# Values' products moved from the middle of the odd up-product to behind it, with the other engines' orders changed to match

## The edit

The values' products come behind the whole odd up-product. Outside tile 0, ScalarE and VectorE bend the odd chunk ahead of the next unit's exponentials and ahead of normalising; ScalarE splits `x_hi` behind the odd `g_hi` and the next unit's `hi_unit`. GpSimd does `pt` and the even `g_lo` first, then the next unit's values, queries and keys, the odd `g_lo`, and `x_lo` last.

```diff
--- before.py
+++ after.py
@@ -787,19 +787,18 @@
                     x_at = pool.snap(parity(t + 1) * (KT * TOK))
                 for c in range(HEADS):
                     u = (t + 1) * HEADS + c
-                    more = attention == 2 or c < HEADS - 2
-                    if more:
+                    lo_pt(u, c % 2)
+                    lo_g(t, 2 * c)
+                    if attention == 2 or c < HEADS - 2:
+                        pool.wait_ge(g_lo_done, t * CH1 + 2 * c + 1)
                         lo_v(u + 2, c + 2)
                         pool.wait_ge(v_lo_done, pv_count(u + 2))
                         lo_q(u + 2, c + 2)
                         pool.wait_ge(q_lo_done, kq_count(u + 2))
-                    lo_pt(u, c % 2)
-                    lo_g(t, 2 * c)
-                    if more:
                         lo_k(u + 2, c + 2)
+                    lo_g(t, 2 * c + 1)
                     if c % 2:
                         lo_x(u, c, x_at)
-                    lo_g(t, 2 * c + 1)
 
             pool.wait_ge(w_lo_done, W1_UNITS)
             nc.gpsimd.memset(pt_turned[:, :, :], 0.0).then_inc(turned_cleared, 1)
@@ -1000,8 +999,13 @@
                         down(t, 2 * c - 1, first)
                     elif not first:
                         down(t - 1, CH1 - 1, False)
-                    values = (u, c, attention == 2 or c < HEADS - 1) if attention else None
-                    up(t, 2 * c + 1, x_at, first, values)
+                    scored = attention == 2 or c < HEADS - 1
+                    if first:
+                        up(t, 2 * c + 1, x_at, True, (u, c, scored))
+                    else:
+                        up(t, 2 * c + 1, x_at, False)
+                        if attention:
+                            mix(u, c, scored)
                     down(t, 2 * c, first)
 
 
@@ -1302,14 +1306,19 @@
                         continue
                     if c == 0 and not first:
                         empty_y(t - 1)
+                    if not first:
+                        bend(t, 2 * c + 1, False)
                     if attention == 2 or c < HEADS - 1:
                         exps(u + 1, (c + 1) % 2, prob, prob)
-                    bend(t, 2 * c + 1, first)
-                    if c % 2:
-                        split_x_pair(u, c, x_at)
+                    if first:
+                        bend(t, 2 * c + 1, True)
+                        if c % 2:
+                            split_x_pair(u, c, x_at)
                     hi_g(t, 2 * c + 1, first)
                     if attention == 2 or c < HEADS - 3:
                         hi_unit(u + 3, c + 3, t * (HEADS // 2) + (c // 2 + 1))
+                    if not first and c % 2:
+                        split_x_pair(u, c, x_at)
                     weights(2 * c + 1)
 
             for u in range(HEADS + 1):
@@ -1664,16 +1673,13 @@
                         empty_y(t - 1)
                     if attention:
                         sum_x(u, c, x_at)
-                    if first:
-                        bend(t, 2 * c + 1, first)
+                    bend(t, 2 * c + 1, first)
                     if more:
                         normalise(u + 1, (c + 1) % 2)
                     if first:
                         lo_g(t, 2 * c + 1)
                         if c % 2:
                             split_x_pair(u, c, x_at)
-                    else:
-                        bend(t, 2 * c + 1, first)
                     if more and u + 1 >= TURNED:
                         turn_probs(u + 1)
 
```

## The computation

```python
# per chunk of 32 queries, batch 4, heads 8, head_dim 64
a = softmax(scale * q_c @ k_full.T);  x = a @ v_full
# x as 3072 x 512
h = x @ w_in                                       # 512 -> 2048, "up"
g = np.maximum(h, 0.0) + alpha * np.minimum(h, 0.0)  # "bend"
y = g @ w_out                                      # 2048 -> 512, "down"
out = (y @ w_a) * (y @ w_b) @ w_out2               # second layer
```

## Baseline

| what | value |
|---|---|
| median of 3 runs | 1134.1 us |
| the profiled execution | 1134.74 us, span 1132.9 us |
| TensorE busy, whole span | 1126.9 us (99%) |
| 260 to 360 us: TensorE, VectorE, ScalarE, GpSimd busy | 100.00, 82.31, 61.50, 71.62 us |
| granted TensorE clock in every stretch | 1.00 |
| longest wait of TensorE | 0.8 us, once |
| matmul of 384 columns, mean from start to end | 334 to 338 ns |
| values' product (L924), mean | 268 ns |
| sums of x (L1601, L1604), means | 950 and 560 ns |
| VectorE's bend (L1625), mean | 615 ns |
| GpSimd's `g_lo` (L774), mean | 1016 ns |

### Its profile

How to read it: one execution, slowest core, us unless ns; L and a number is a source line. 1 busy time by engine, 2 the same in 40 slices (tenths; PEclk the granted TensorE clock), 3 DMA queues, 4 the chain that set the end, 5 groups by cost and what they waited for, 6 DMA issues and landing times.

```text
span 1132.9 us, 18870 instructions
## 1 busy us (share of the span) xinstructions
PE 1126.9 (99%) x6006; PEld 1028.7 (91%) x6007; DVE 868.5 (77%) x2090; ACT 643.2 (57%) x1502; POOL 427.5 (38%) x405
## 2 busy tenths in 40 slices
PE   9999999999999999999999999999999999999998
PEld 7999999999999999999999888888888888888887
DVE  6888888888888888888444798997666897666675
ACT  7876656566666565655344555565445565444453
POOL 6997777777777776775244000000000000000000
PEclk9999999999999999999999999999999999999999
DMA  8353212112121121220212645578211178211054
GB/s 293 120 182 107 84 64 91 63 62 91 63 91 62 63 91 62 81 82 12 104 38 71 227 149 213 205 252 284 77 53 59 38 247 273 94 40 73 1 192 162
DMA packets 35800, 130.72 MB, mean 115 GB/s; under 512 B 3472, under 2 KB 7952, under 8 KB 33424
## 3 DMA queue, kind: packets, MB, share of 16 engines
q1 hardware_dynamic: 34528, 128.14, 33.2%
q10 hardware_dynamic: 1200, 1.70, 0.4%
HBM read 106.24 MB, written 23.59 MB: 115 GB/s over the span
## 4 chain that ended last, share of the span: by engine, by line
PE 94%; POOL 3%; DMA 1%; DVE 1%; issue 1%; ACT 1%; SPq 0%; DVEq 0%; POOLq 0%; ACTq 0%
PE bank L833 15%; PE bank L835 15%; PE bank L834 15%; PE bank L839 10%; PE bank L840 10%; PE bank L841 10%; PE pair_ps L839 5%; PE pair_ps L840 5%; PE pair_ps L841 5%; PE pair_ps L853 2%; PE pair_ps L924 2%; POOL w_first L730 1%; POOL kq L715 0%; DMA y_stage<-w 0%; DMA pairs_early<-pairs 0%
## 5 line engine op out<-in xcount | busy, mean ns | idle before, releaser
L774 POOL TENSOR_TENSOR g_lo<-g_raw,g_hi 128x384 fp32r<-128x384 f32 x96 | 97.5, 1016 | 78.8 <-ACT g_hi L1249 78.8
L840 PE MATMUL bank<-yc,ws 128*128 128x512 f32 x324 | 126.0, 389 | 0.0
L839 PE MATMUL bank<-yc,ws 128*128 128x512 f32 x324 | 126.0, 389 | 0.0
L841 PE MATMUL bank<-yc,ws 128*128 128x512 f32 x324 | 126.0, 389 | 0.0
L1249 ACT ACTIVATE g_hi<-g_raw 128x384 fp32r<-128x384 f32 x128 | 67.3, 526 | 92.2 <-DVE g_raw L1625 88.9
L1581 DVE STREAM_TRANSPOSE pt_turned<-prob 32x128 f32<-32x128 f32 x384 | 115.5, 301 | 4.6
L1211 ACT ACTIVATE prob<-prob,neg_max 96x128 f32<-96x128 f32 x220 | 85.7, 391 | 45.4 <-DVE neg_max L1555 45.2
L1625 DVE SCALAR_TENSOR_TENSOR g_raw<-g_neg,al,bank 128x384 f32<-128x384 f32 x128 | 78.7, 614 | 42.6 <-ACT g_neg L1241 39.6
L1241 ACT ACTIVATE g_neg<-bank 128x384 f32<-128x384 f32 x128 | 62.9, 491 | 81.0 <-PE bank L835 80.5
L1419 ACT ACTIVATE p_split<-p_all 128x512 fp32r<-128x512 f32 x126 | 77.2, 630 | 53.1 <-PE bank L841 39.3
L1601 DVE TENSOR_REDUCE x_raw<-pair_ps 64x384 f32<-64x768 f32 x56 | 53.2, 950 | 60.7 <-PE pair_ps L924 60.6
(11 more groups left out here) (197 smaller groups left out, 3227.6 us busy)
## 6 DMA issues: line engine op xcount, KB each, us to landing
wo_parts<-wo_dram SPq DMA_DIRECT2D x42, 768.0 KB, 4.8
u_raw<-units SPq DMA_DIRECT2D x53, 576.0 KB, 3.7
wr<-w_ab SPq DMA_DIRECT2D x18, 1024.0 KB, 5.1
wo_dram<-wo_stage SPq DMA_DIRECT2D x14, 768.0 KB, 8.7
y_dram<-y_stage SPq DMA_DIRECT2D x6, 768.0 KB, 4.2
out<-o_stage SPq DMA_DIRECT2D x9, 512.0 KB, 4.7
y_stage<-w SPq DMA_DIRECT2D x16, 256.0 KB, 2.9
wr<-y_dram SPq DMA_DIRECT2D x8, 512.0 KB, 5.6
```

Source lines behind the costliest of these rows:

```text
L774: nc.gpsimd.tensor_tensor(g_lo[:, j % 2], g_raw[:, :], g_hi[:, j % 2].bitcast(F32), ALU.subtract)\
L839: nc.tensor.matmul(out_ap, w_hi, m_hi, start=first, stop=False, skip_group_check=True)
L840: nc.tensor.matmul(out_ap, w_hi, m_lo, start=False, stop=False, skip_group_check=True)
L841: return nc.tensor.matmul(out_ap, w_lo, m_hi, start=False, stop=True, skip_group_check=True)
```

## Expected

The prediction took TensorE, busy throughout, to set the end; new waits for `x_lo` at six tile ends, 5 x 2.1 + 1.5 = 12 us, gave 1146.2 us, slower, range 1141 to 1150.

## Measured

The edit cost 1.4% of the run time.

The change made the kernel slower: 1151.01 us against 1134.28 us, medians of four runs each; the ratio is 1.0144 (95% interval 1.0128 to 1.0159), 16.7 us. That is 1 us above the top of the predicted range.

The account below looks back on a forecast made before the run.

Parts of the forecast that it names:

- TensorE sets the end, so only a new wait counts: Where the change acts: TensorE busy throughout, one 384-column product every 0.173 us; removing work elsewhere gains nothing.
- The chain from the values' products to `x_lo`: Values' products move from 302.60 to 303.64, sums of x end at 305.80, `x_lo` near 309.85, wanted at 307.74.
- Six waits, 12 us: Tile ends: TensorE waits about 2.1 us for `x_lo` behind tiles 1 to 5, 1.5 us behind tile 6.
- the sum ended with the waits: Forecast total: 5 x 2.1 + 1.5 = 12 us of waits at tile ends, with no term for time behind them.
- Elsewhere no wait, with thin margin: Other rounds: turned probabilities come 1.1 us later, but GpSimd's even `g_lo` stays about 0.7 us ahead of its down-product.
- An uninterrupted up-product saves nothing in the end: Odd up-product: some 0.04 us may be saved by not interrupting it, but the down-product behind probably pays it.

## Looking back

### Why the prediction was too low, though its mechanism was right

The main cause of the 16.7 us is that at the end of six tiles TensorE waits for the last pair's `x_lo`, about 2.2 us each and 1.4 us the sixth, 12.1 us together (by the jumps between starts of products, each less the usual 0.173 us). The change put `x_hi` behind the odd `g_hi` and the next unit's split on ScalarE, and `x_lo` behind the odd `g_lo` on GpSimd, while the next tile's first up-product reads that pair in its fourth quarter. With that one pair put back to the front of both queues, and all else of the change kept, the kernel took 1138.9 us instead of 1151.0. In the trace of the changed kernel ScalarE's order ended last at five tile ends (GpSimd stood 0.44 to 0.45 us until `x_hi` was done) and GpSimd's odd `g_lo` at the sixth; the run put both back at once, so neither was tried alone.

- **TensorE sets the end, so only a new wait counts.** Right. Rounds away from a tile end take 9.26 us before and after, but for the first of tile 1 (below).
- **The chain from the values' products to `x_lo`.** The prediction laid it out from durations of the profile before: `x_lo` 6.21 us behind the start of the values' products, wanted 4.10 us behind it. Measured: 6.11 (255.11 - 249.00) and 4.10 (253.10 - 249.00). This sum was nearly exact because each engine's queue was followed in program order, with the start-to-start cost of each instruction.
- **Six waits, 12 us.** Right: 12.1 us, and the predicted 1.5 us for the sixth was 1.4. Restarting adds about 0.1 us a time, as the first product behind a wait holds the next for 0.27 us instead of 0.173.
- **The step that failed: the sum ended with the waits.** It took for granted that TensorE goes on at full speed behind them. Behind three of the five waits of some 2.2 us the granted clock was at its lower level, 0.50 to 0.52; the products came every 0.32 us, and it cost 1.4 to 1.6 us in the round behind and 4.7 us in all. The other executions have it too: the mean granted clock of all four was 0.996 to 0.997, where the kernel before had 1.00. When idle products, whose result nothing uses, filled most of each wait, the clock stayed at 1.00 and the time fell to 1147.6 us, though `x_lo` was as late as in the changed kernel. The Trainium skill says on the page "TensorE: Matmul & The Clock Gate", under "HAM oscillation — how this bites in real kernels", that a kernel whose TensorE waited for a transfer behind each group of products lost its clock in every wait and started the next group at the lower one. The trace agrees in kind, with 4.7 us of slower products beside 12.7 us of waits and restarts; but the page's waits are longer, and here waits of 2.2 us did it three times in five.
- **The whole account.** Waits and restarts 12.7, clock 4.7, less 1.3 us by which the profiled execution was ahead at the first changed round: 16.1 of the 16.4 us by which the span grew. Of the 1.3 us, 1.0 arose in tile 0, where the order is unchanged; the kernel with the idle products, which has the same tile 0, was not ahead there. The other 0.3 us belongs to the change: the first round of tile 1 took 9.58 us before and 9.26 us in every kernel with the values' products behind the up-product. About 0.2 us of what is left is a short stop for the odd `g_lo` in the last rounds of tile 6 (0.29 us between the starts at 554.21 and 554.50).
- **Elsewhere no wait, with thin margin.** Right but for that one stop: GpSimd's even `g_lo` ended 0.70 us ahead of its down-product (248.72 and 249.42), as forecast. The change's parts lean on each other here: with the values' products moved back into the middle and the new orders kept, they waited 41 times for the maxima, which came late because the exponentials now stand behind the odd bend, and the kernel took 1165.9 us.
- **An uninterrupted up-product saves nothing in the end.** Right but for the 0.3 us of the first round of tile 1: elsewhere, tile ends aside, the round is 9.26 us either way, as the down-product behind takes over the restart.

Why the rest did not go when the pair was put to the front: that kernel took 1138.9 us, 4.2 us above the kernel before. At each of five tile ends its trace shows three short stops of TensorE, some 0.8 us together: for `x_lo` itself (0.2), for the odd `g_lo`, which GpSimd finished late behind it (0.3), and for VectorE, which emptied the banks of the tile's result late (0.2 to 0.3). This was read from the timeline; none of the three was tried by itself.

### What to carry to other kernels

Before an off-path step is pushed behind others in a queue, look for the one round in which its result is wanted at once: here 42 of 48 rounds did not care, and the last one of each of six tiles paid for all. Follow each queue in program order up to the consumer's own start and write down the slack; two numbers from one timeline gave it within 0.1 us. When the forecast contains a wait of the engine that sets the end, price the time behind the wait as well: look in the trace for what that engine's products cost once it has stood still.

### What the runs showed of the hardware

- TensorE's granted clock fell to 0.50 to 0.52 behind waits of 2.1 to 2.2 us in three of five cases of one execution, and stayed at 1.00 behind the sixth, of 1.4 us (each the jump between starts less 0.173 us). With the values' products in the middle and the new orders kept, five tile-end waits of 1.8 to 1.9 us, measured alike, left it at 1.00. Why waits as long as each other were followed by different clocks was not explained by any run.
- GpSimd and VectorE slowed each other. With the last pair's `x_hi` and `x_lo` put back to the front, normalising took 1.48 us instead of its usual 0.69 while GpSimd worked on `x_lo`, and the `g_lo` started beside it took 1.47. In the changed kernel 47 odd `g_lo` began while VectorE was normalising, and took 1.22 to 1.25 us each; in the kernel before, all 96 took 1.00 to 1.03. The Trainium skill's page "SBUF — State Buffer", under "SBUF: two separate sides", describes a lock on a port pair that the two engines share, with the loser blocked for the whole instruction of the other. The numbers fit that in the main: normalising began 0.10 us behind the start of `x_lo` and ended at 252.74, 0.55 us behind its end, and `g_lo` ended 0.87 us behind the end of normalising. No run took the two apart.
